# First expert layer: where two thirds of y are turned into rows

**Profiler page.** One profiled execution on the slowest core, in us unless ns is written; L12 is line 12 of the kernel. 1 busy time (PEld: TensorE's weight loads), 2 busy tenths in 40 slices (PEclk: granted clock), 3 DMA queues, 4 the chain that ended last, 5 costly groups with the idle time before them and its releaser, 6 DMA issues.

```text
span 664.4 us, 15670 instructions
## 1 busy us (share of the span) xinstructions
PE 623.4 (94%) x4965; PEld 585.3 (88%) x4966; DVE 433.3 (65%) x959; ACT 311.7 (47%) x522; POOL 171.2 (26%) x204
## 2 busy tenths in 40 slices
PE   7999999999459999999999999994899999999996
PEld 6788888888359999999999999994899999999996
DVE  6887998998548484655565675744465556447742
ACT  3677677766223444343434444431553535436640
POOL 8312225334610023314131405053111010111111
PEclk9999999999669999999999999997899999999999
DMA  9999967751337072735252544611476455465610
GB/s 154 135 206 185 212 127 158 149 109 57 121 101 260 3 273 66 249 109 203 88 204 84 220 158 144 225 36 66 148 265 225 140 195 167 140 236 179 206 36 25
DMA packets 144186, 100.69 MB, mean 152 GB/s; under 512 B 106287, under 2 KB 135066, under 8 KB 144144
## 3 DMA queue, kind: packets, MB, share of 16 engines
q1 hardware_dynamic: 136976, 87.42, 49.0%
q0 software_dynamic: 7168, 12.73, 5.3%
HBM read 79.46 MB, written 30.08 MB: 165 GB/s over the span
## 4 chain that ended last, share of the span: by engine, by line
PE 80%; DVE 8%; issue 6%; POOL 4%; DMA 1%; ACT 1%; SPq 1%; POOLq 0%; DVEq 0%
PE bank_a L1042 8%; PE bank_a L1043 7%; PE bank_a L1044 7%; PE banks_y L1053 4%; PE banks_y L1051 4%; PE banks_y L1052 4%; PE bank_b L1042 3%; PE bank_b L1044 2%; PE bank_b L1043 2%; PE bank_b L828 2%; PE banks_y L898 2%; PE banks_y L906 2%; PE banks_s L1064 2%; PE banks_s L885 2%; PE bank_b L1051 2%
## 5 line engine op out<-in xcount | busy, mean ns | idle before, releaser
L1492 DVE TENSOR_TENSOR w_lo<-raw_w,w_hi 128x768 fp32r<-128x768 f32 x128 | 115.1, 952 | 33.3 <-ACT w_hi L1184 33.2
L1184 ACT ACTIVATE w_hi<-raw_w 128x768 fp32r<-128x768 f32 x128 | 99.1, 835 | 10.0 <-issue 10.0
L1042 PE MATMUL bank_a<-x_hi,w_hi 128*128 128x384 f32 (+2 forms) x288 | 97.7, 339 | 1.2 <-DVE x_lo L1850 0.7
L1043 PE MATMUL bank_a<-x_lo,w_hi 128*128 128x384 f32 (+2 forms) x288 | 95.5, 332 | 0.0
L1044 PE MATMUL bank_a<-x_hi,w_lo 128*128 128x384 f32 (+2 forms) x288 | 95.5, 331 | 0.0
L719 POOL DMA_INDIRECT sorted_rows<-row_send,slot_idx x32 | 34.0, 1061 | 202.7 <-DVE slot_idx L1839 195.3
L729 POOL DMA_INDIRECT out<-row_send,out_idx x24 | 23.9, 997 | 170.9 <-DVE row_send L1906 155.5
L1042 PEld LDWEIGHTS bank_a<-x_hi,w_hi 128*128 128x128 f32 x288 | 54.4, 189 | 5.9 <-issue 4.1
L1390 ACT ACTIVATE h_hi<-bank_a 128x384 fp32r<-128x384 f32 (+1 forms) x48 | 21.6, 450 | 73.0 <-PE bank_a L1044 73.0
L1043 PEld LDWEIGHTS bank_a<-x_lo,w_hi 128*128 128x128 f32 x288 | 54.4, 189 | 0.6
L1044 PEld LDWEIGHTS bank_a<-x_hi,w_lo 128*128 128x128 f32 x288 | 54.3, 188 | 0.7
(11 more groups left out here) (290 smaller groups left out, 1517.8 us busy)
## 6 DMA issues: line engine op xcount, KB each, us to landing
raw_w<-in_moe_w SPq DMA_DIRECT2D x30, 1536.0 KB
sorted_rows<-pad_row SPq DMA_DIRECT2D x8, 582.0 KB
raw_f<-in_f_logit SPq DMA_DIRECT2D x32, 144.0 KB
raw_k<-in_k SPq DMA_DIRECT2D x32, 144.0 KB, 3.7
raw_q<-in_q SPq DMA_DIRECT2D x32, 144.0 KB, 4.0
raw_v<-in_v SPq DMA_DIRECT2D x32, 144.0 KB, 3.5
xs<-sorted_rows SPq DMA_DIRECT2D x11, 388.0 KB, 4.4
xs<-sorted_rows SPq DMA_DIRECT2D x16, 194.0 KB, 3.2
```

Source lines behind the costliest of these rows:

```text
L1042: pe.matmul(bank, hi, x_hi[:, kd, 0:size], start=(kd == 0), stop=False)
L1043: pe.matmul(bank, hi, x_lo[:, kd, 0:size], start=False, stop=False)
L1184: act.activation(w_hi[:, sl, :], raw_w[:, sl, :], ACT.Copy).then_inc(w_split_hi, 1)
L1492: dve.tensor_tensor(w_lo[:, sl, :], raw_w[:, sl, :], w_hi[:, sl, :].bitcast(F32), ALU.subtract).then_inc(w_split_lo, 1)
```

**Old kernel.**

| | us |
|---|---|
| median of 3 runs (lowest, highest) | 665.23 (664.47, 666.31) |
| span of the profiled execution | 664.4 |
| TensorE busy | 623.4 (94%) |
| VectorE busy | 433.3 (65%) |
| ScalarE busy | 311.7 (47%) |
| TensorE's waits, 190 to 470: for the plan, the first rows, one x_lo | 6.3, 1.8, 0.7 |

**Task.**

```python
def _moe_ref(x, expert_emb, tau, w1, w2):          # first layer
    ...
    for e in range(E):
        mask = expert_idx == e
        h = np.maximum(x[mask] @ w1[e], 0.0)       # 384 -> 1024
        out[mask] = gate_w[mask, None] * (h @ w2[e])   # 1024 -> 384
def _moe2_ref(x, w_skip, w_gate, w1, w2):          # second layer
    do_compute = x @ w_skip > 0
    logits = x[do_compute] @ w_gate
    ...                                            # expert, gate, the same two products, added to x
```

**Change tried.** The parts (kd, slot) with kd 0 and 1 of slots 0, 1 and 3 leave the block behind the next unit's expansion 0. They are issued within the last contraction (kd 2) of their own unit, those of slot 0 behind kf 0 and the others behind kf 1; in units of 384 rows the parts of slot 3 are not issued. The six other parts stay. The block behind the first unit's expansion 0 has six parts as well, and behind the last unit only the six late parts are left.

```diff
-                EARLY_PARTS = [(kd, slot) for slot in (0, 1, 3) for kd in range(2)]
-                LATE_PARTS = [part for part in ALL_PARTS if part not in EARLY_PARTS]
+                LATE_PARTS = [(kd, slot) for kd, slot in ALL_PARTS if kd == KD - 1 or slot == 2]
+
+                def turn_early(u, parts, copied, s=s):
+
+                    pe.wait_ge(s["y_copied"], KD * u + KD + copied)
+                    for kd, slot in parts:
+                        n = slot_rows(slot)
+                        pe.matmul(ps_turn[slot][0:n, kd, :], y_t[:, kd, slot * P:slot * P + n], turn_t[:, kd, :], start=True, stop=True)
...
                         if kf == 0:
-                            turn_rows(u, ALL_PARTS, KD)
+                            turn_rows(u, LATE_PARTS, KD)
...
                             if kd == 1 and kf == 4:
                                 take_mixed(u + 1)
+                            if kd == 2 and kf == 0:
+                                turn_early(u, [(0, 0), (0, 1)], 1)
+                            if kd == 2 and kf == 1:
+                                turn_early(u, [(1, 0), (1, 1)] + ([(0, 3), (1, 3)] if size == LARGE else []), 2)
...
                     last = total_units(pe, 0)
-                    turn_rows(last, EARLY_PARTS, 2)
                     turn_rows(last, LATE_PARTS, KD)
```

**Effect.** Change in run time: +0.43%.

The changed kernel takes 668.33 us (median of 8 runs, 665.94 to 669.88) against 665.82 us for the kernel before beside it (8 runs, 664.47 to 667.28). The ratio is 1.0043, 95% interval 1.0026 to 1.0059: slower by about 2.9 us, between 1.7 and 3.9 us (the two medians lie 2.5 us apart).

A forecast was written before the change was run, and what follows sets the result against it. TensorE was taken to bound the first expert layer: 10.7 us added in last contractions, 0.8 + 3.0 + 1.4 + 0.9 = 6.1 us back, net +4.6 us; predicted 669.8 us, range 667.0 to 672.3.

The forecast's parts named there:

- That TensorE bounds the layer: First expert layer: TensorE goes from unit to unit almost without a gap, so parts put into last contractions add time there.
- The size of that cost: Last contractions: 0.95 or 1.4 us plus 0.1 us per return to fp32r; 1.15 us in five units, 1.65 in three.
- That the chain ahead of the routing doesn't follow TensorE forward: Unit start: weight split, h_lo and routing don't wait for the turning, so TensorE stops before fourth and sixth expansions.
- What is regained in spite of it: Four later small units: TensorE, 1.5 us earlier after the shorter block, regains about 0.2 us in each, 0.8 us together.
- The large units: Three large units: four expansions take 1.2 us more, so about 1.0 us is usable in each, 3.0 us together.
- the first unit 1.4 us as forecast: First unit: gains 1.4 us from the shorter block, since h_lo follows TensorE there.
- the layer's end 1.0 us (forecast 0.9): After the layer's last contraction: the routing chain starts about 0.9 us sooner.
- The way to the other side: Unit starts: weight split and h_lo move ahead with TensorE, giving 663.3 us; chance of faster 0.12.

**Why the forecast of slower was right, and where its sum was off.**

**The main cause of the measured outcome.** The change takes 1.41 us out of the block of turning matmuls (those that turn y back into rows, behind a unit's first expansion) in each of eight units, 11.3 us, and adds 9.9 us to the last contractions. With the 1.0 us at the layer's end it would gain 2.4 us, but TensorE then arrives early at its fourth and sixth expansions and stops for h_lo (the low half of an expanded slice, which VectorE forms behind its split of the second weights): 0.83 to 1.01 us in each of the four later small units (384 rows), 0.16 to 0.52 us in each large one (448 rows), 4.5 us together. With half of the second weights' split moved to later in the unit, the changed kernel took 664.6 us instead of 668.3 us, while the same move in the kernel before changed nothing that the times show (666.3 against 666.2 us). This pair shows the cause: the chain of weight split, h_lo and routing. The move costs TensorE 1.0 to 1.1 us in the first contractions in both kernels, so what the stops cost is, if anything, more than the 3.7 us between those two times.

**That TensorE bounds the layer, so that parts put into the contraction cost their time: right.** With the early parts issued there in addition to the full block, the layer took 9.6 us more in the trace, and the kernel 7 to 17 us more by its interval.

**The size of that cost: 10.7 us forecast, 9.9 us measured.** The forecast had 0.12 us for each instruction, and 0.1 us more for each of two returns to fp32r weights. In the large units the total fitted (1.65 against 1.63 us); in the small ones it was too much (1.15 against 1.01 us). In a small unit each of the two groups of four takes 0.38 us where four instructions at the block's pace of 0.12 us would be 0.47 us, and the matmul behind it runs 0.10 us long (0.27 us to its successor instead of 0.17). Together that is 0.48 us, so there the slow return is no addition to the plain time of the group. In a large unit it is: the group of eight takes 1.17 us where eight at the same pace would be 0.94 us, and the matmul behind it runs 0.11 us long as well. Why the two groups differ, no run shows.

The Trainium skill ("FP8 and Floating Point Precision", TensorE Precision Notes) says that true FP32 makes four passes through the array. An estimate from it, 4 x 137 columns at 2.4 GHz, is 0.23 us for a part, and the trace agrees: 1.41 us for the six parts of slots 0 and 1 in the full block, 0.235 us each, at a granted clock of 1.00.

**That the chain ahead of the routing doesn't follow TensorE forward: right in the main, and it decides the sign.** After the shorter block the fourth and sixth expansions of the small units stop, at the places foretold; in two of the three large units only the sixth does. Moving half of the weight split later took the stops away in all seven units, which shows the chain as their cause.

**What is regained in spite of it: the step that was mis-sized.** The forecast had 1.5 us freed and only 0.2 us of it regained in each of the four later small units; it was 1.41 less 0.83 to 1.01, so 0.40 to 0.58 us, 2.0 us in all instead of 0.8. The forecast read the slack off the third unit, whose sixth expansion came 0.09 us after its h_lo, and took the whole chain to stand still. One link of it did follow TensorE: in the kernel before, the second h_lo waited for its h_hi, which waits for the second expansion. In the second unit VectorE's first two h_lo ended 7.59 us after the unit's first expansion began; after the change the second one had no wait, and they ended at 7.25 us, while ScalarE's split began at 1.88 us in both. In the third unit the sixth expansion started 9.21 us after the block's start, not 9.62, but 0.24 us of that isn't the change's: ScalarE's split began 1.85 us after the end of the contraction instead of 2.09 us, and it began at 1.85 us too in the traces of two kernels that kept the full block (early parts issued in both places; split moved). The third unit of the kernel before was a late one.

The large units regained 3.4 us (forecast 3.0), the first unit 1.4 us as forecast, the layer's end 1.0 us (forecast 0.9). All returns together are 7.8 us, not 6.1; with the cost at 9.9 us that is +2.1 us by the terms, where the forecast had +4.6 us, and +2.9 us measured (1.7 to 3.9).

**The way to the other side, a faster kernel at 663.3 us because the split and h_lo would move ahead: it did not happen by itself.** The chain ahead of the routing had to be shortened by moving half of the split, and then the kernel came to 664.6 us.

**What to carry to other kernels.**

Before moving work of the bounding engine out of a stretch, look at what the next waits in that stretch hang on: if it is a chain on other engines that starts from an earlier event, the stretch has a floor, and work taken out beyond the slack above that floor comes back as a wait, while it costs in full where it is put. Here 1.41 us were taken out of a small unit's stretch and under 0.6 us came back. Read the slack off several units: the one that was looked at was the tightest. The Trainium skill ("Perfetto Trace Analysis", Optimization Strategies) says to work on the engines that block the critical path when the matmul engine waits for them; the runs agree: shortening the chain gave nothing before the change (ratio 0.9999), where TensorE didn't wait for it, and 3.7 us after it. An edit that tests as worthless may be the one that another needs.

**What the runs showed that had not been expected.**

The view of waits shows under half of the stops. For the changed kernel (columns: total us, times, longest):

```profile
PE bank_b L1042 <- DVE h_lo L1872: 1.6, 4, 0.4
...
PE bank_a L1042 <- DVE h_lo L1872: 0.5, 3, 0.2
```

That is 2.1 us, where the distances from start to start give 4.5 us. A matmul of 384 columns is recorded as 0.34 us long while the next can start after 0.17 us, so a stop first disappears in that overlap: the timeline gives the fourth expansion of the third unit 0.20 us of waiting, but it begins 1.92 us after the third one (264.23 after 262.31 us), which takes 1.56 us without a stop. And TensorE's busy time rose from 623.4 to 624.4 us with fewer matmuls. In a pipelined stretch compare starts, not idle time.
